# Moving work between the engines in the opening stage of a linear-attention and MLP kernel

### What is the reference?

```python
# q, k, v, f_logit: (4, 8, 768, 48)
f = 1 / (1 + exp(-f_logit))
for t in range(768):                       # decayed linear attention
    state = f[t][:, None] * state + outer(k[t], v[t])
    y[t] = q[t] @ state
x = y, heads side by side                  # (4, 768, 384)
u = x + (x.T @ U @ V).T                    # U (768, 32), V (32, 768): mixes the tokens
x2 = u + relu(u @ w_ch1) @ w_ch2           # 384 -> 1536 -> 384
# then a gated MLP: gelu(x2 @ w_in), layer norm, w_sg over the tokens, w_out, + x2
```

### What was edited?

In the first stage the keys of chunks 1 to 5 are multiplied by `growth` on GpSimd. The low half of x is made on TensorE, which transposes x into the bank again and adds minus the high half by a product with a negated identity; ScalarE then copies the bank out. The old state is added on TensorE, by a product with the identity into the bank of the sums. The fillers ahead of the scores are gone, and those ahead of the output are 3 and not 6. The low halves of U and of one half of V go from GpSimd to VectorE, and the weight pieces change places.

```diff
-FILL_SCORES = 6
-FILL_OUTPUT = 6
+FILL_OUTPUT = 3
...
-            return n // NC * (NC - 2) + min(n % NC, NC - 2)
+            return (n // NC - 1) * (NC - 2) + min(n % NC, NC - 2)
...
+            def grow_k(n):                                        # GpSimd
+                k = fkq[:, n % RING, 1, :, :]
+                pool.wait_ge(scan_done, HP * (n + 1))
+                pool.wait_ge(k_in[n % RING], 16 * uses(n))
+                nc.gpsimd.tensor_tensor(k, k, growth[:, :, :], ALU.mult).then_inc(kd_done, 1)
...
+            def lo_of_V():                                        # GpSimd: second half of V
                 pool.wait_ge(w_hi, 2)
+                pool.wait_ge(scores_done, NC)
+                nc.gpsimd.tensor_tensor(Vs[1][:, NT:S], V_raws[1][:, NT:S], Vs[0][:, NT:S].bitcast(F32),
+                                        ALU.subtract).then_inc(V_lo, 1)
...
                 ends_of(n)
+                if n < NC - 1:
+                    grow_k(n + 1)
+                if n == NC - 1:
+                    lo_of_V()
...
+            def lo_of_x(n):                                       # ScalarE
+                act.wait_ge(x_less, n + 1)
+                split_hi(nc, xs[1][:, n % NC, :], y_bank(n)[:, 0:C]).then_inc(x_lo, 1)
+
+            def minus_one():
+                act.wait_ge(const_ready, 3)
+                split_hi(nc, minus[:, :], ident[:, :], scale=-1.0).then_inc(minus_ready, 1)
...
                     rows_of_kd(n)
+                    if n > 1:
+                        lo_of_x(n - 2)
                     seed(n + 1)
-                    exp(n + 2)
                     if n:
                         hi_of_x(n - 1)
+                    exp(n + 2)
                     gate(n + 2)
...
                 rows_of_kd(NC - 1)
+                lo_of_x(NC - 3)
                 hi_of_x(NC - 2)
                 keep_xT(NC - 1)
+                lo_of_x(NC - 2)
...
-                if n % NC:                                        # VectorE: update_state
+                if n > NC and n % NC:
                     nc.vector.tensor_tensor(old, new, old, ALU.add).then_inc(state_added, 1)
...
                     scan(n + 1)                                   # VectorE: alone
-                    grow_k(n + 1)
                     mask(n)
                     decay_q(n + 1)
-                    if n:
-                        lo_of_x(n - 1)
                     update_state(n)
+                    if n == 3:
+                        lo_of_U()
+                    if n == 4:
+                        lo_of_V()
                 mask(NC - 1)
                 scan(NC)
                 grow_k(NC)
-                lo_of_x(NC - 2)
                 lo_of_piece(0)
 
-            PIECES = {(0, 3): 2, (0, 6): 3, (0, 8): 4, (1, 0): 5, (1, 1): 6, (1, 2): 7}
+            PIECES = {(0, 2): 2, (0, 6): 3, (0, 7): 4, (0, 9): 5, (1, 0): 6, (1, 1): 7}
...
+            def less_x(n):                                        # TensorE
+                pe.wait_ge(minus_ready, 1)
+                pe.wait_ge(x_hi, n + 1)
+                for i in range(CT):
+                    nc.tensor.matmul(y_bank(n)[:, i * P:(i + 1) * P], xT[:, i, n % NC * P:(n % NC + 1) * P],
+                                     ident[:, :], start=i == 0, stop=False, is_transpose=True)
+                nc.tensor.matmul(y_bank(n)[:, 0:C], minus[:, :], xs[0][:, n % NC, :], start=False, stop=True)\
+                    .then_inc(x_less, 1)
...
                 if n % NC < NC - 1:                               # TensorE: output_of
+                    summed = 0 < n < NC
                     for hp in range(HP):
                         for r in range(2):
                             rows, first = slice(64 * r, 64 * r + D), (P - D) * r
-                            mm = nc.tensor.matmul(ps_yu[rows, 1, (2 * hp + r) * D:(2 * hp + r + 1) * D],
-                                                  kd_rows[:, hp, rows], v[:, n % RING, hp, first:first + D],
-                                                  start=True, stop=True)
+                            out = ps_yu[rows, 1, (2 * hp + r) * D:(2 * hp + r + 1) * D]
+                            if summed:
+                                nc.tensor.matmul(out, ident[0:ROWS, rows], state[:, hp, r * D:(r + 1) * D],
+                                                 start=True, stop=False)
+                            mm = nc.tensor.matmul(out, kd_rows[:, hp, rows], v[:, n % RING, hp, first:first + D],
+                                                  start=not summed, stop=True)
...
                 for n in range(NC):                               # TensorE: alone
-                    if n:
-                        fill_scores(n)
+                    if n > 1:
+                        less_x(n - 2)
                     scores_of(n)
                     if n:
                         turn_x(n - 1)
...
                     if n < NC - 1:
                         turn_kd(n + 1)
+                less_x(NC - 2)
```

More of the change, by code:

```diff
@@ L38, with split_hi @@
 DECAY_MIN = 2.0 ** -62
-def split_hi(nc, out, src, func=ACT.Copy):
-    return nc.scalar.activation(out, src, func)
+def split_hi(nc, out, src, func=ACT.Copy, scale=1.0):
+    return nc.scalar.activation(out, src, func, scale=scale)
 def matmul_split(nc, out, lhs, rhs, start, stop):
@@ L90, in attention_and_first_mlp @@
         causal = sb("causal", [P, P])
+        minus = sb("minus", [P, P], F32R)
         ps_sc = ps("ps_sc", [P, 2, 512])
@@ L109, in attention_and_first_mlp @@
         x_hi, x_lo = sem("x_hi"), sem("x_lo")
+        minus_ready, x_less = sem("minus_ready"), sem("x_less")
         U_in, V_in = sem("U_in"), sem("V_in")
         w1_in, w2_in = [[sem(f"w{w}_in{i}") for i in range(4)] for w in (1, 2)]
-        w_hi, w_lo, piece_lo = sem("w_hi"), sem("w_lo"), sem("piece_lo")
+        w_hi, U_lo, V_lo, piece_lo = sem("w_hi"), sem("U_lo"), sem("V_lo"), sem("piece_lo")
         filled, hi_done, lo_done = sem("filled"), sem("hi_done"), sem("lo_done")
@@ L204, in w2_piece @@
             return w[:, 3 * i:3 * i + 3, :]
-        U_LO, V_LO = 1, 3
         def sync(sp):
@@ L284, in ends_of @@
                 nc.gpsimd.tensor_copy(ends[:, n, :], fkq[:, n % RING, 0, :, P - 1]).then_inc(ends_done, 1)
[L286 to L291, removed]
+            def grow_k(n):
[4 more added lines that the diff above has]
+            def lo_of_V():
                 pool.wait_ge(w_hi, 2)
-                cols = slice(half * NT, (half + 1) * NT)
-                nc.gpsimd.tensor_tensor(Vs[1][:, cols], V_raws[1][:, cols], Vs[0][:, cols].bitcast(F32),
-                                        ALU.subtract).then_inc(w_lo, 1)
+                pool.wait_ge(scores_done, NC)
+                nc.gpsimd.tensor_tensor(Vs[1][:, NT:S], V_raws[1][:, NT:S], Vs[0][:, NT:S].bitcast(F32),
+                                        ALU.subtract).then_inc(V_lo, 1)
             constants()
@@ L401, in alone @@
                 gate(1)
+                minus_one()
                 for n in range(NC - 1):
@@ L587, in lo_of_x, with lo_of_U, lo_of_V @@
                                         ALU.subtract).then_inc(x_lo, 1)
+            def lo_of_U():
+                dve.wait_ge(w_hi, 1)
+                hi, lo = U_parts[:, :, :, 0, :], U_parts[:, :, :, 1, :]
+                nc.vector.tensor_tensor(lo, U_raw_parts[:, :, :, 1, :], hi.bitcast(F32), ALU.subtract).then_inc(U_lo, 1)
+            def lo_of_V():
+                dve.wait_ge(w_hi, 2)
+                nc.vector.tensor_tensor(Vs[1][:, 0:NT], V_raws[1][:, 0:NT], Vs[0][:, 0:NT].bitcast(F32),
+                                        ALU.subtract).then_inc(V_lo, 1)
             def lo_of_piece(i):
@@ L699, in mix_x @@
                 if b == 0:
-                    pe.wait_ge(w_lo, U_LO)
+                    pe.wait_ge(U_lo, 1)
                 for n in range(NC):
@@ L713, in spread_mixed @@
                 if b == 0 and th == 0 and i == 0:
-                    pe.wait_ge(w_lo, V_LO)
+                    pe.wait_ge(V_lo, 2)
                 nc.tensor.matmul(out, mix[:, i * P:(i + 1) * P], Vs[0][:, th * NT:(th + 1) * NT],
@@ L762, in keep_busy @@
                     nc.tensor.matmul(out, ident[:, :], ident[:, :], start=True, stop=True)
-            def fill_scores(n):
-                unless_first(pe, mask_done, n - 1)
-                keep_busy(scores_banks(n)[:, 0, 0:P], FILL_SCORES)
             def fill_output(n):
```

### What did one profiled run look like?

One profiled execution on the slowest core, in us unless ns is written; L12 is line 12 of the kernel. 1 busy time (PEld: TensorE's weight loads), 2 busy tenths in 40 slices (PEclk: granted clock), 3 DMA queues, 4 the chain that ended last, 5 costly groups with the idle time before them and its releaser, 6 DMA issues.

```text
span 700.7 us, 13094 instructions
## 1 busy us (share of the span) xinstructions
PE 691.8 (99%) x5507; PEld 662.2 (95%) x5507; DVE 408.9 (58%) x731; ACT 238.7 (34%) x436; POOL 82.4 (12%) x95
## 2 busy tenths in 40 slices
PE   8999999999999999999999999999999999999997
PEld 8988899999999999999999999999989999998997
DVE  7979956648556548556525233286563555556254
ACT  6557424425423415324304222273033205213310
POOL 1111000000000000000000312134032003203000
PEclk9999999999999999999999999999999999999999
DMA  8991111322112212110002304230130030001001
GB/s 246 288 274 51 55 56 56 120 66 87 59 55 56 89 55 90 55 42 7 30 1 80 113 1 168 75 96 1 36 100 1 1 118 19 1 29 39 1 1 70
DMA packets 28428, 48.84 MB, mean 70 GB/s; under 512 B 3040, under 2 KB 14528, under 8 KB 28368
## 3 DMA queue, kind: packets, MB, share of 16 engines
q1 hardware_dynamic: 25168, 43.27, 20.4%
q10 hardware_dynamic: 3200, 4.72, 1.9%
HBM read 38.54 MB, written 9.44 MB: 68 GB/s over the span
## 4 chain that ended last, share of the span: by engine, by line
PE 94%; DVE 3%; DMA 1%; issue 1%; ACT 0%; SPq 0%; DVEq 0%
PE ps_m L49 14%; PE ps_m L51 14%; PE ps_m L50 14%; PE psum L51 12%; PE psum L50 12%; PE psum L49 12%; PE ps_yu L809 5%; PE ps_sc L782 3%; PE ps_yu L831 1%; PE ps_m L704 1%; PE ps_m L762 1%; PE ps_sc L793 1%; PE ps_yu L693 1%; PE ps_m L809 1%; DMA v<-v_rows_dram 1%; PE ps_m L715 1%
## 5 line engine op out<-in xcount | busy, mean ns | idle before, releaser
L49 PE MATMUL ps_m<-hid_h,w_h 128*128 128x384 f32 x288 | 98.5, 342 | 1.1 <-DVE w_l L593 1.1
L49 PE MATMUL ps_m<-uT_h,w_h 128*128 128x384 f32 x288 | 98.2, 341 | 0.5 <-DVE w_l L593 0.5
L51 PE MATMUL ps_m<-hid_h,w_l 128*128 128x384 f32 x288 | 96.4, 335 | 0.0
L51 PE MATMUL ps_m<-uT_h,w_l 128*128 128x384 f32 x288 | 96.4, 335 | 0.0
L50 PE MATMUL ps_m<-uT_l,w_h 128*128 128x384 f32 x288 | 96.3, 334 | 0.0
L50 PE MATMUL ps_m<-hid_l,w_h 128*128 128x384 f32 x288 | 96.3, 334 | 0.0
L513 DVE SCALAR_TENSOR_TENSOR hid_l<-ps_m,hid_h 128x384 fp32r<-128x384 f32 x96 | 52.7, 555 | 58.4 <-ACT hid_h L43 58.4
L43 ACT ACTIVATE hid_h<-ps_m 128x384 fp32r<-128x384 f32 x96 | 46.7, 490 | 104.0 <-PE ps_m L51 103.9
L49 PE MATMUL psum<-w_sgT_h,vn_h 128*128 128x384 f32 x192 | 64.1, 334 | 0.0
L50 PE MATMUL psum<-w_sgT_l,vn_h 128*128 128x384 f32 x192 | 64.1, 334 | 0.0
L51 PE MATMUL psum<-w_sgT_h,vn_l 128*128 128x384 f32 x192 | 64.1, 334 | 0.0
(11 more groups left out here) (155 smaller groups left out, 1429.0 us busy)
## 6 DMA issues: line engine op xcount, KB each, us to landing
fkq<-fkq_dram SPq DMA_DIRECT2D x71, 224.0 KB, 3.2
v<-v_rows_dram SPq DMA_DIRECT2D x24, 256.0 KB, 4.0
w_raw<-moe_w_ch_dram SPq DMA_DIRECT2D x8, 576.0 KB, 7.3
x_dram<-stage ACTq DMA_DIRECT2D x8, 576.0 KB, 3.0
out_dram<-o_sb SPq DMA_DIRECT2D x24, 192.0 KB, 1.9
x_a<-x_dram SPq DMA_DIRECT2D x2, 1152.0 KB, 6.2
w_sgT_raw<-moe_w_sgT_dram SPq DMA_DIRECT2D x6, 384.0 KB, 5.4
x_b<-x_dram SPq DMA_DIRECT2D x2, 1152.0 KB, 7.4
```

The lines of the kernel that those rows point to most:

```text
L49: nc.tensor.matmul(out, lh, rh, start=start, stop=False)
L51: return nc.tensor.matmul(out, ll, rh, start=False, stop=stop)
```

### How long did it take before?

| what | value |
|---|---|
| median of three runs | 702.47 us (702.18 to 704.59) |
| the profiled execution's own time, and its span | 702.42 us, 700.7 us |
| TensorE, VectorE, ScalarE, GpSimd busy over the span | 99%, 58%, 34%, 12% |
| granted TensorE clock, every slice up to 80 us | 1.00 |
| VectorE busy, 12 to 16 us and 28 to 32 us | 3.90 and 3.93 of 4.00 us |
| mean of one scan (four a chunk), of each of the three decay passes | 403 ns; 683, 692, 692 ns |
| low half of x, state add, state times decay, on VectorE | 550, 557, 558 ns |
| turned keys, turned x on the chain, each chunk | 0.53, 0.48 us |
| start of the output products of chunks 1 to 5 on the chain | 18.50, 25.47, 32.44, 39.40, 46.37 us |
| mask of chunk 0: start on the chain | 10.86 us |
| gates (f) of chunk 6: issued, and ScalarE's wait for them ended | 29.57 us, 38.70 us |
| transfers, 0 to 60 us | 14.57 MB, mean 243 GB/s |

### What was predicted before the run?

TensorE and VectorE were taken as both nearly full in the first stage. Four loops (1.9 us) plus the start (1.3) less U's low half (0.3) made 2.9 us, giving 699.6 us, range 697.6 to 702.0.

### Did it help?

The changed kernel takes 697.85 us (median of six runs, 697.09 to 699.43), the kernel before 702.73 us in the runs beside it. The profiled execution took 697.09 us, with a span of 695.4 us.

A forecast was written before the change was run, and what follows sets the result against it.

The forecast's parts named there:

- the sum of 2.9 us: First stage: total gain from four loops (1.9 us) and the start (1.3), less 0.3 for U's low half on VectorE.
- 1.9 us for the four loops: First stage: four loops of 6.5 us, each 0.47 us less than the 6.97 before, give 1.9 us.
- TensorE and VectorE are both nearly full, so both have to be relieved: First stage: TensorE holds the 6.97 us chain, with 2.7 us of fillers a chunk hiding VectorE, itself at 7.0 us.
- the x12 of its rows: First stage, TensorE: read as 12 filler products before the scores and 12 before the output, 2.7 us a chunk.
- VectorE's loop is 7.0 us: First stage before the change: scans, key product, mask, decay, low half and state passes make 7.0 us a chunk on VectorE.
- The new loop takes 6.5 us: First stage: mask, output, sums, turned keys, low half, scores and about 0.3 us handing over make 6.5 us, 0.47 less.
- The start gives 1.3 us: Start of the first stage, bound by VectorE: mask and scan each come 0.6 to 0.7 us earlier, a 1.3 us gain.
- The low half of U takes back 0.3 us: First stage: the low half of U, now on VectorE, costs 0.3 us of the gain.
- GpSimd's slower product just fits beside the mask: First stage: GpSimd needs 1.34 us for the larger key product, running beside the mask of 1.22 us.
- The moved weight pieces are neutral: Weight pieces at their new places: taken as neither gain nor loss.
- The strongest way to the other side is the transfers: Transfers nearly saturated to 50 us: ScalarE stalls, moved pieces delay the second stage's evacuations, time 704.5 us; slower by over 0.5%: 0.08.

### Why was the prediction right in its direction and too small?

**The main cause of the measured 5.2 us** is a first stage that is 4.7 us shorter: four loops of 6.1 to 6.4 us where they took 6.97 (2.95 us), and a start that is 1.79 us shorter. It came from the fillers cut on TensorE together with the key product moved from VectorE to GpSimd. A further 2.0 us come from the weight pieces' new places: in the second stage low halves of weights are now ready when TensorE wants them. 1.3 us are given back at the very end. The first two are 6.7 us in the trace at the output of chunk 7 and 6.65 us at the last arithmetic (697.95 to 691.30 us); the span fell by 5.3 us.

**What failed in the forecast** is the sum of 2.9 us. It had 1.9 us for the four loops, which gave 2.95; 1.3 us for the start less 0.3 for the low half of U, which gave 1.79 and less than 0.1; nothing for the moved weight pieces, which gave 2.0; and nothing for the end, which took 1.3 back. The pieces are the largest miss, and the lost end hides part of it: that the total is off by no more than 2.3 us is in part luck.

**"TensorE and VectorE are both nearly full, so both have to be relieved": right.** Cutting the fillers alone in the kernel before shortened the loop only to 6.71 us, with VectorE never waiting. The time stayed at 702.14 us, ratio 0.9991; its last arithmetic ended 1.6 us earlier, but its last store took 3.5 us to land and not 1.9. Putting all the fillers back into the changed kernel gave 705.01 us and a loop of 7.86 us, slower than before the change. Only both together bring the loop to 6.13 us. The forecast took the x12 of its rows for 12 filler products; each product is two such instructions, so there were 6 before the scores and 6 before the output. Their time, 1.35 us each, it had right.

**"VectorE's loop is 7.0 us": 0.3 us too long.** Without fillers it was 6.71 us. The sum of the mean durations overstates a list of instructions on VectorE: a pass of 0.69 us is followed after 0.61 and a subtraction of 0.55 after 0.47, where the next one doesn't use the result, and after 0.72 to 0.73 where a pass of 0.69 us is used by the next. The Trainium skill, "Perfetto Trace Analysis", section "Summary: the profiler window per engine type", says that VectorE's spans in a profile run from the arithmetic to the acknowledged write and leave the prefetch before it out. The trace shows spans that overlap by 0.08 us; which part of them overlaps, no row here shows.

**"The new loop takes 6.5 us": the first took 6.13 us.** Its parts on the chain: output 1.75, sums 0.89, turned keys 0.53, low half 0.50, scores 1.09, and 1.37 us from the scores over the mask to the next output. The forecast had 1.68, 0.98, 0.53, 0.7, 1.09 and 1.5: the low half was 0.2 us too dear (its transposes follow one another at 0.11 us each behind the turned keys, and the product on the negated identity adds 0.17), the sums 0.1, the mask with its two handings-over 0.1. The four loops together took 24.92 us, since the last was stretched by late gates.

**"The start gives 1.3 us": it gave 1.79.** It is the key product that gives it: with that one move undone the output of chunk 1 starts at 18.50 us, as in the kernel before.

**"The low half of U takes back 0.3 us": less than 0.1.** The subtraction takes 0.55 us on VectorE at 32.13 us, and the masks before and behind it are 6.22 us apart where the loop before had 6.14; it fell into time in which VectorE had waited.

**"GpSimd's slower product just fits beside the mask": right for the changed kernel.** It takes 1.28 us (1.34 forecast), and VectorE waited 0.9 us for it over the whole stage. Only at the start, ahead of the decay passes of chunk 1, does the chain of waits run over it. There is no room left: with the low half of x back on VectorE and the loop at 5.82 us, VectorE waited about 0.3 us for it in each loop.

**What each move is worth** was not asked in the forecast, and differs widely. The key product on GpSimd is worth 2.9 us at chunk 5, and 1.7 us by the medians or 2.5 us by the ratios. The low half of x on TensorE is worth nothing: with it back on VectorE the kernel took 696.57 us, ratio 0.9911 against 0.9926, since the subtraction fits into VectorE's wait for the sums. In one execution of that kernel, though, the granted TensorE clock fell to 0.50 for 3.4 us behind an idle stretch of 1.55 us, and cost it 1.3 us. With the state add back on VectorE the loop was 5.95 us, shorter, yet the kernel took 699.65 us; there the gates of chunk 6 were taken 1.7 us later and held the stage up. Why they were late is not settled.

**"The moved weight pieces are neutral": wrong, by 2.0 us, and the step that failed most.** In the kernel before, TensorE waited 0.5 us and 1.1 us for low halves of weights that VectorE had put behind other work. The page before shows both as idle time before the three-pass products; the forecast put the move at nothing without asking what the new places would do to these waits. In the changed kernel they are gone. With the old places put back they returned at 0.4 and 1.0 us, and the way from the output of chunk 5 to that of chunk 7 went from 37.79 back to 39.75 us (39.76 before the change).

**"The strongest way to the other side is the transfers": not this way, but they are near.** ScalarE waited 1.4 us for the gates of chunk 6 in the changed kernel, and the next output started 0.3 us later than the mask would have let it. With the same first stage and only the weight pieces put back, another execution took those gates at 38.87 us, not 37.11, and the output of chunk 5 came 1.76 us later, 1.4 of them in the last loop. Loading the gates ahead of the weights took ScalarE's wait away and moved neither the start of that output (42.39 us) nor the median (697.55 us) in a way that can be told. So late gates lengthen the stage in some executions, and the engines' loop ends it in the others.

**Not in the forecast at all: the end.** The changed kernel loses 1.3 us behind its last arithmetic, because the last store lands 3.2 us after its issue and not 1.9. A fetch of instructions (queue q8) lies in that time. Whether one lies there changes with the number of instructions in TensorE's list: with six filler products more, in places where TensorE waits, the fetch was gone from there, the store landed after 1.9 us and the kernel took 696.33 us. The Trainium skill, "Runtime: NRT & Kernel Launch", section "Instruction fetch mechanics", says that an engine's instructions come in blocks of 16 KiB, 256 instructions, by a queue of its own, and that a taken branch to a place outside the blocks at hand fetches first. The trace agrees with the block: 45 fetches on q8 carry 0.74 MB, 16 KB each. The program has a branch on a flag behind its last product; that this branch is what fetches isn't shown, nor how the fetch holds up the store. That moving it takes the delay away is shown in one trace and in the times of that kernel.

The forecast put most of its chance on a change within 0.5%; the measured one is 0.74%.

### What carries over to other kernels?

Where two engines are equally full and one of them is filled up with idle products, cut the fillers and relieve the other engine in the same step, and look at the granted clock of TensorE afterwards in more than one execution; then take the loop from start to start in the trace and not from a sum of durations. Move first the work that stands between a new state and the next thing that waits for it: here one product on an otherwise little used engine did most of it, and work that fits into an existing wait is best left where it is. Before calling a moved item neutral, look up what waits for it now, and when two versions end with different tails, compare the end of the last arithmetic as well as the end of the span.

### What was not expected of the hardware?

Over ten profiled executions of different kernels, the last store of 192 KB took 1.9 us from issue to landing in the two with no q8 fetch in its time (the kernel before, and the changed one with six filler products more), and 2.7 to 4.0 us in the eight with one. Six more products of TensorE, 24 instructions, took the median from 697.85 to 696.33 us; in the traces 1.4 of the 1.6 us between the two spans lie behind the last arithmetic.

The gates of chunk 6, behind the same loads in the same order, took 9.7 us from issue to use in one kernel (27.40 to 37.11 us) and 11.1 us in another with an identical first stage (27.81 to 38.87 us), while the transfers ran at 250 to 340 GB/s, the 16 DMA engines all but fully busy.

The granted TensorE clock was 1.00 in every microsecond from 4 us to 690 us in nine of the ten traces. In the tenth, with the low half of x back on VectorE, it was at 0.50 from 41.2 to 44.5 us, behind 1.55 us in which TensorE had nothing to do; in another kernel it stood idle 1.51 us in the same place and kept its clock.
